# Slot factors before features, slot loads before the factors' transfers, and other ticks for the splits of weights

## The chip, the cores and the metric

The kernel runs on one NeuronCore of a Trainium2 chip. The metric is the device time of one execution in microseconds, as the median over several executions. The engines are TensorE (PE in the profile; PEld is its loading of weights), VectorE (DVE), ScalarE (ACT), GpSimd (POOL) and SyncE (SP), which here only issues transfers. ScalarE issues a few transfers too. Each engine works through its own instructions in the order in which they are written and waits on semaphores.

## The reference

One block of attention with a memory, then two feed-forward layers, all in 32-bit floating point:

```python
scores = causal(q @ k.T / sqrt(D));  a = softmax(scores);  local = a @ v     # B=4, H=8, S=576, D=64
q_p = elu(q) + 1
mem_out = (q_p @ M_prev) / (q_p @ z_prev + 1e-6)
x = sigmoid(beta) * mem_out + (1 - sigmoid(beta)) * local                    # then to 2304 x 512
h = x @ w_in                # 512 x 2048
x = (0 if h <= -1, h if h >= 1, else (h + 1)**2 / 4) @ w_out
h = x @ w_in2;  out = max(0.01 * h, h) @ w_out2
```

## The kernel before

**Slots.** The 32 heads make 16 pairs, and each pair is done in two parts of its queries, so there are 32 slots. A slot goes through three stages, one per step n: it is `front` in step n, `back` in step n+1, `last` in step n+2. As front: TensorE makes the scores of two heads (L480), VectorE takes the row maxima (`row_max`, L904, L905), ScalarE the exponentials (`exps`, L662), and TensorE the memory product from the features phi (L516), which ScalarE copies out (`memory_out`, L678). The features of slot n are made one step ahead: `least_q` (min(q,0), VectorE, L951), `phi_exponent` (ScalarE, L713), `phi_sum` (VectorE, L956). As back: `turn_sums` (L563) transposes the reciprocal sums, `transposes` (L531) the weights, `plain_weights` copies them out (ScalarE L683 for the first head, VectorE L911 for the second), `plain_values` (L544) multiplies them with v, `plain_sum` (L917) copies the result.

**Factors.** The softmax sums and the memory norms are to be spread over partitions. SyncE cuts the norms out of the memory product (`cut_norms`, L341, L342), VectorE forms the reciprocals and multiplies them with the gates (`factors`, L938, L940, L942; the last increments rn_gated), `send_norms` (L349) and `send_sums` (L355) write them to DRAM, and `spread_factors` (L365, two transfers) reads them back, broadcast over 64 partitions each, once both have landed. GpSimd then scales the memory part (`scale_memory`, L1141) and adds it up (`finish`, L1147, L1149); in the last step of the opening VectorE does this (L1017 to L1023). ScalarE and VectorE split the finished slot into a high and a low part (`split_slot`, L820, L1052), which are the X of the first layer.

**Weights.** First weights come as 512 KB units of two 128x512 slices (`wa`), second ones likewise (`wb`). Of each, ScalarE makes the high part (L799 and L804 for a unit, L809 and L812 for a slice), GpSimd the low part of the first weights (`split_first` L1192, `split_weights` L1197), VectorE that of the second ones (`split_second` L1042, `split_weights` L1047). Each 32-bit product of the two layers is three matmuls of such parts (L607 to L609 in `hidden`, L629 to L631 in `output`).

**Order.** Steps 0 to 5 are the opening: each engine has a function `opening(n)` with its instructions in a fixed order. From step 6 on time is counted in ticks, eight per step; tick (n, k) is tick k of step n. Each engine has a function `slot(n, k)` with what it does for the slots in that tick, and around it the feed-forward units: a unit U is two slices of hidden values for 256 tokens. On TensorE `hidden(0)` stands at (5, 6) and (5, 7), `hidden(1)` at (6, 0) and (6, 1), `output(0)` at (6, 4) and (6, 5); from then on two ticks of `hidden(U+1)` and two of `output(U)` take turns. The table `WEIGHTS_AT` gives the tick at which slice f of the weights is split, on ScalarE, VectorE and GpSimd alike. In a tick the split stands behind `slot(n, k)` and, on VectorE and ScalarE, behind the unit's own steps. VectorE's `plain_weights` of the second head is at (n, 4), `plain_sum` at (n, 6), `factors` at (n, 7); GpSimd's `scale_memory` is at (n, 7) and `finish` at (n+1, 0). `hidden(U)` waits for the slice's low first weights, `output(U)` for its low second weights.

**Loads.** SyncE loads the rows of slot n+2 in step n of the opening (`load_qkm`, L329, 384 KB), then the v of slot n+1 (`load_v`, L334, 192 KB); `store_tail` (L373) writes 32 KB of the finished slot. Even and odd slots have different places. ScalarE loads units 0 to 2 of the first layer's weights (`load_first` L791, `load_second` L794), SyncE the later ones (L415, L418).

## Time and profile before

| | us |
|---|---|
| median of the runs (3: 1041.58 to 1043.38) | 1042.03 |
| the profiled execution | 1044.11 |
| its span, first to last instruction | 1042.3 |
| TensorE busy | 1019.0 |
| ScalarE, GpSimd, VectorE busy | 531.2, 426.6, 424.9 |
| mean granted clock of TensorE, share of full speed | 0.995 |

The page's busy shares are averages over the whole span. The opening takes about the first 53 us, the stage in which slots and the first layer run together the next ones, and then come pure feed-forward stretches. In the timeline, the time in brackets is how long the engine had stood idle before the instruction, and what released it. The ends of matmuls are modelled, so a group of matmuls overlaps the next one by a little.

### The profile page before, as it was taken

How to read it: one execution, taken by the hardware profiler on the slowest of the kernel's cores; microseconds unless marked ns; L12 is line 12 of the kernel's file. 1: busy time of each engine (PE TensorE's matmuls, PEld its weight loads, DVE VectorE, ACT ScalarE, POOL GpSimd, SP SyncE). 2: the span in 40 equal slices, each digit the busy share in tenths (PEclk: the TensorE clock that was granted, in tenths of full speed). 3: DMA queues.
4: the chain of work that ended last, by engine and by line, in shares of the span. 5: the costliest groups of instructions: out<-in, count | busy, mean ns of one | idle time of the engine just before them, and what ended most of it. 6: DMA issues, size and time to landing. Idle time of an engine off the chain costs nothing.

```text
span 1042.3 us, 18210 instructions
## 1 busy us (share of the span) xinstructions
PE 1019.0 (98%) x7008; PEld 921.3 (88%) x7008; DVE 424.9 (41%) x1082; ACT 531.2 (51%) x1153; POOL 426.6 (41%) x380
## 2 busy tenths in 40 slices
PE   6799999999999999999999999999999999999997
PEld 4589999999999999999999999888888888888896
DVE  6667656655555555555531237211121221211111
ACT  5578777767676766767643457222222222322221
POOL 2367746465546445464432258322222222222221
PEclk9899999999999999999999999999999999999999
DMA  5565222322322322232201056000100100100010
GB/s 137 156 176 178 51 85 63 79 63 69 88 58 61 84 66 69 75 63 64 68 19 42 21 182 220 4 21 1 61 21 1 61 21 1 39 22 0 1 42 20
DMA packets 81638, 66.44 MB, mean 64 GB/s; under 512 B 52816, under 2 KB 71184, under 8 KB 81552
## 3 DMA queue, kind: packets, MB, share of 16 engines
q1 hardware_dynamic: 80688, 62.14, 22.0%
q10 hardware_dynamic: 864, 3.15, 1.0%
q8 instruction: 55, 0.90, 0.4%
q14 instruction: 31, 0.25, 0.1%
HBM read 54.53 MB, written 10.66 MB: 63 GB/s over the span
## 4 chain that ended last, share of the span: by engine, by line
PE 89%; issue 2%; ACT 2%; DMA 2%; DVE 2%; POOL 1%; SPq 0%; POOLq 0%; DVEq 0%; ACTq 0%
PE Hp L607 13%; PE Hp L609 12%; PE Hp L608 12%; PE Yp L629 7%; PE Yp L630 6%; PE Yp L631 6%; PE At L635 6%; PE At L637 6%; PE At L636 6%; PE At L556 5%; PE At L531 4%; PE At L480 4%; PE At L516 2%; ACT prob L662 1%; DMA Rh_raw<-short 1%
## 5 line engine op out<-in xcount | busy, mean ns | idle before, releaser
L1202 POOL TENSOR_TENSOR Gl<-Gl_raw,Gh 128x512 fp32r<-128x512 f32 x144 | 192.3, 1336 | 429.9 <-ACT Gh L850 429.7
L607 PE MATMUL Hp<-Xh,WAh 128*128 128x256 f32 (+1 forms) x704 | 217.7, 309 | 1.1 <-POOL WAl L1197 1.1
L608 PE MATMUL Hp<-Xl,WAh 128*128 128x256 f32 (+1 forms) x704 | 212.6, 302 | 0.0
L609 PE MATMUL Hp<-Xh,WAl 128*128 128x256 f32 (+1 forms) x704 | 212.6, 302 | 0.0
L1068 DVE TENSOR_TENSOR Gl_raw<-Hp,Gl_raw 128x512 f32<-128x512 f32 x72 | 49.8, 691 | 296.9 <-ACT Gl_raw L842 296.9
L629 PE MATMUL Yp<-Gh,WBh 128*128 128x256 f32 x576 | 169.8, 295 | 0.1
L630 PE MATMUL Yp<-Gl,WBh 128*128 128x256 f32 x576 | 162.6, 282 | 0.0
L631 PE MATMUL Yp<-Gh,WBl 128*128 128x256 f32 x576 | 162.5, 282 | 0.0
L842 ACT ACTIVATE Gl_raw<-Hp 128x512 f32<-128x512 f32 x72 | 43.1, 598 | 229.7 <-PE Hp L609 229.7
L607 PEld LDWEIGHTS Hp<-Xh,WAh 128*128 128x128 f32 x704 | 134.1, 190 | 10.4 <-issue 1.9
L850 ACT ACTIVATE Gh<-Gl_raw 128x512 fp32r<-128x512 f32 x144 | 91.0, 632 | 100.1 <-DVE Gl_raw L1068 52.2
L608 PEld LDWEIGHTS Hp<-Xl,WAh 128*128 128x128 f32 x704 | 134.3, 191 | 5.0
L609 PEld LDWEIGHTS Hp<-Xh,WAl 128*128 128x128 f32 x704 | 134.2, 191 | 5.0
L629 PEld LDWEIGHTS Yp<-Gh,WBh 128*128 128x128 f32 x576 | 109.8, 191 | 5.5 <-issue 4.7
L630 PEld LDWEIGHTS Yp<-Gl,WBh 128*128 128x128 f32 x576 | 110.0, 191 | 0.0
L631 PEld LDWEIGHTS Yp<-Gh,WBl 128*128 128x128 f32 x576 | 109.8, 191 | 0.0
L662 ACT ACTIVATE prob<-prob,negmax 128x320 f32<-128x320 f32 (+2 forms) x160 | 87.8, 550 | 28.0 <-DVE negmax L905 28.0
L635 PE MATMUL At<-WBh,Gh 128*128 128x512 f32 x256 | 99.6, 389 | 0.0
L636 PE MATMUL At<-WBl,Gh 128*128 128x512 f32 x256 | 99.6, 389 | 0.0
L637 PE MATMUL At<-WBh,Gl 128*128 128x512 f32 x256 | 99.6, 389 | 0.0
L1070 DVE SCALAR_TENSOR_TENSOR Gl_raw<-Gl_raw,Hp 128x512 f32<-128x512 f32 x72 | 49.4, 686 | 101.7 <-ACT Gl_raw L846 101.7
L844 ACT ACTIVATE Gl_raw<-Hp,half 128x512 f32<-128x512 f32 x72 | 49.2, 683 | 63.2 <-PE Hp L609 63.0
(149 smaller groups left out, 1968.4 us busy)
## 6 DMA issues: line engine op xcount, KB each, us to landing
raw<-long SPq DMA_DIRECT2D x16, 480.0 KB, 4.6
WAl_raw<-w_in SPq DMA_DIRECT2D x13, 512.0 KB, 5.1
WBl_raw<-w_out SPq DMA_DIRECT2D x13, 512.0 KB, 3.7
Vs_raw<-vv SPq DMA_DIRECT2D x16, 320.0 KB, 3.4
yT_scratch<-xraw SPq DMA_DIRECT2D x9, 512.0 KB, 3.9
prob<-yT_scratch SPq DMA_DIRECT2D x9, 512.0 KB, 4.7
raw<-short SPq DMA_DIRECT2D x11, 384.0 KB, 4.3
bc<-rn_scratch SPq DMA_DIRECT2D x32, 128.0 KB, 2.9
```

The lines of the kernel that those rows point to most:

```text
L607: pe.matmul(h, WAh[:, f, j, :], xh, start=(j == 0), stop=False)
L608: pe.matmul(h, WAh[:, f, j, :], xl, start=False, stop=False)
L609: last = pe.matmul(h, WAl[:, f, j, :], xh, start=False, stop=(j == DT - 1))
L629: pe.matmul(y, WBh[:, f, w], gh, start=(f == 0 and j % 2 == 0), stop=False, skip_group_check=True)
L630: pe.matmul(y, WBh[:, f, w], gl, start=False, stop=False, skip_group_check=True)
L631: last = pe.matmul(y, WBl[:, f, w], gh, start=False, stop=(f == FT - 1), skip_group_check=True)
L635: pe.matmul(y, gh[:, w], WBh[:, f, :], start=(f == 0), stop=False)
L636: pe.matmul(y, gh[:, w], WBl[:, f, :], start=False, stop=False)
L637: last = pe.matmul(y, gl[:, w], WBh[:, f, :], start=False, stop=(f == FT - 1))
L662: sc.activation(p, p, ACT.Exp, scale=-1.0, bias=negmax[:, h, i:i + 1], accum_out=rn[:, col[h]:col[h] + 1]).then_inc(p_exp, 1)
L850: sc.activation(Gh[:, U % 2, :], act[:, U % 2, :], ACT.Copy).then_inc(g_hi, 1)
L1202: gp.tensor_tensor(Gl[:, U % 2, :], act[:, U % 2, :], Gh[:, U % 2, :].bitcast(F32), ALU.subtract).then_inc(g_lo, 1)
```

## The change

It does five things. (1) In `opening(0)` VectorE does `factors(0)` before `phi_sum(1)` and not behind it, and in `opening(1)` GpSimd waits for rn_gated of slot 0 before `split_first(0)`. (2) In openings 0 to 3 SyncE issues `load_qkm(front + 2)` ahead of `spread_factors(back)` and not behind it; in openings 4 and 5 the order stays. (3) ScalarE's `load_second(1)` moves from opening 3 to opening 5. (4) In opening 5 ScalarE does `split_slot(3)` and the issues of the three loads before `split_first(1)`. (5) `WEIGHTS_AT` gives the slices 4 to 15 other ticks; slices 6, 10 and 14 are split at (n, 6), and there GpSimd's `scale_memory` waits for that split's semaphore first.

```diff
--- before.py
+++ after.py
@@ -106,7 +106,7 @@
 OTHER_BANKS = 6
 
 
-WEIGHTS_AT = {((G0 + 1 + 2 * i) // 8, (G0 + 1 + 2 * i) % 8): 4 + i for i in range(12)}
+WEIGHTS_AT = {(6, 4): 4, (6, 5): 5, (6, 6): 6, (7, 1): 7, (7, 2): 8, (7, 5): 9, (7, 6): 10, (8, 1): 11, (8, 2): 12, (8, 5): 13, (8, 6): 14, (9, 1): 15}
 
 LOAD_WEIGHTS_AT = {(6, 1): 3, (6, 5): 4, (7, 1): 5, (7, 5): 6, (8, 1): 7}
 
@@ -401,9 +401,12 @@
                 if back is not None:
                     send_sums(back)
                 cut_norms(front)
+                if n < OPENING - 2:
+                    load_qkm(front + 2)
                 if back is not None:
                     spread_factors(back)
-                load_qkm(front + 2)
+                if n >= OPENING - 2:
+                    load_qkm(front + 2)
                 load_v(front + 1)
                 if last is not None:
                     store_tail(last)
@@ -768,10 +771,11 @@
                 if n > 0:
                     exps(front, 0)
                 if n == OPENING - 1:
-                    split_first(1)
                     split_slot(last)
+                    load_second(1)
                     load_first(2)
                     load_second(2)
+                    split_first(1)
                 if n > 0:
                     phi_exponent(front + 1)
                 exps(front, 1)
@@ -781,8 +785,6 @@
                     split_slot(last)
                 if n == 2:
                     load_first(1)
-                if n == 3:
-                    load_second(1)
                 if n == OPENING - 1:
                     split_second(1)
 
@@ -998,10 +1000,13 @@
                 if n == OPENING - 1:
                     split_slot(last)
                 least_q(front + 1)
+                if n == 0:
+                    factors(front)
                 phi_sum(front + 1)
                 if back is not None:
                     plain_sum(back)
-                factors(front)
+                if n > 0:
+                    factors(front)
                 if last is not None and n < OPENING - 1:
                     split_slot(last)
                 if n == OPENING - 1:
@@ -1168,11 +1173,15 @@
                         gp.wait_ge(f_lo, split_before(coming + 1))
                     else:
                         gp.wait_ge(g_lo, (8 * n + 6 - G0) // 4 + 1)
+                    if (n, 6) in WEIGHTS_AT:
+                        gp.wait_ge(wa_lo, WEIGHTS_AT[n, 6] + 1)
                     scale_memory(back)
 
             def opening(n):
                 front, back, last = stage(n)
                 if n == 1:
+
+                    gp.wait_ge(rn_gated, 1)
                     split_first(0)
                 if last is not None and n < OPENING - 1:
                     if last == 0:
```

## Rows read from the trace of the kernel before

**Rows 1.** The page of the kernel before: busy time and share; one costly group.
```profile
PE 1019.0 (98%) x7008; PEld 921.3 (88%) x7008; DVE 424.9 (41%) x1082; ACT 531.2 (51%) x1153; POOL 426.6 (41%) x380
...
L607 PE MATMUL Hp<-Xh,WAh 128*128 128x256 f32 (+1 forms) x704 | 217.7, 309 | 1.1 <-POOL WAl L1197 1.1
```

**Rows 2.** Engines by stretch: busy us (instructions), then granted clock, DMA share, GB/s.
```profile
24.00:36.00 12.00, 10.58 (x73) 8.20 (x71) 7.33 (x33) 8.91 (x33) 6.01 (x8) 1.00 0.46 128
...
44.00:46.00 2.00, 0.66 (x10) 0.52 (x6) 1.32 (x4) 1.78 (x8) 0.00 (x0) 0.90 0.07 25
46.00:52.00 6.00, 5.67 (x20) 4.21 (x21) 5.01 (x25) 3.27 (x10) 0.00 (x0) 0.50 0.68 170
```

**Rows 3.** The chain of waits over 12 to 70 us: start, us, what.
```profile
12.18 2.07 DVE rnr L942
...
31.27 3.15 DMA rn_scratch<-rt
...
35.84 7.47 DMA Rh_raw<-short
...
48.06 2.75 PE At L531 x12
50.82 2.96 PE At L544 x12
```

**Rows 4.** Timeline, 10 to 56 us: start, us, engine, line, instruction, [idle before <-releaser].
```profile
10.79 0.49 DVE L956 SCALAR_TENSOR_TENSOR phi<-Rh_raw,phi 128x320 f32<-128x320 f32 x1 [1.14 <-ACT phi L713]
...
11.68 0.18 DVE L938 TENSOR_TENSOR rnr<-rn,rn_tiny 128x16 f32<-128x16 f32 x1 [0.39 <-DMA rn<-mem]
11.86 2.34 POOL L1192 TENSOR_TENSOR WAl<-WAl_raw,WAh 128x1024 fp32r<-128x1024 f32 x1 [9.12 <-ACT WAh L799]
...
14.16 0.48 DVE L905 CUSTOM_DVE_ANT_0 prob<-Hp,mask 128x320 f32<-128x320 f32 x1
...
14.29 0.37 PE L563 MATMUL At<-ident,rnr 128*6 128x128 f32 x1 [3.42 <-DVE rnr L942]
...
22.04 0.17 DVE L942 TENSOR_TENSOR rnr<-rnr,rn_gate 128x16 f32<-128x16 f32 x1
...
53.43 2.40 POOL L1192 TENSOR_TENSOR WAl<-WAl_raw,WAh 128x1024 fp32r<-128x1024 f32 x1 [11.13 <-DVE Xl L1052]
...
54.07 2.11 DVE L956 SCALAR_TENSOR_TENSOR phi<-raw,phi 128x320 f32<-128x320 f32 x1 [0.54 <-ACT phi L713]
```

**Rows 5.** Timeline of all engines, 36 to 50 us.
```profile
36.39 0.42 ACT L820 ACTIVATE Xh<-PTl_raw 128x256 fp32r<-128x256 f32 x1 [0.97 <-POOL PTl_raw L1149]
...
36.74 0.81 PE L516 MATMUL At<-phi,raw 64*128 64x320 f32 x4
...
43.33 0.33 DVE L951 TENSOR_SCALAR phi<-Rh_raw 128x320 f32<-128x320 f32 x1 [3.08 <-DMA Rh_raw<-short]
...
46.63 1.44 PE L516 MATMUL At<-phi,Rh_raw 64*128 64x320 f32 x4
...
48.37 1.01 DVE L1017 TENSOR_TENSOR PTl_raw<-mem,PTl_raw 64x320 f32<-64x320 f32 x2
```

**Rows 6.** Timeline: TensorE in slot 6, GpSimd's last split of first weights.
```profile
68.21 1.30 PE L544 MATMUL At<-PTh_raw,xraw 128*128 128x320 f32 x6 [1.63 <-DVE PTh_raw L911]
...
115.62 1.71 POOL L1197 TENSOR_TENSOR WAl<-WAl_raw,WAh 128x512 fp32r<-128x512 f32 x1
```

**Rows 7.** DMA issues at 19.9, 34.5, 36.4, 37 and 50.5 us: KB, us to landing.
```profile
Rh_raw<-short SPq DMA_DIRECT2D x1, 384.0 KB, 4.1
...
bc<-rn_scratch SPq DMA_DIRECT2D x2, 160.0 KB, 3.3
...
WBl_raw<-w_out ACTq DMA_DIRECT2D x1, 512.0 KB, 7.1
...
left_scratch<-PTl_raw SPq DMA_DIRECT2D x1, 32.0 KB, 7.2
...
WAl_raw<-w_in ACTq DMA_DIRECT2D x1, 512.0 KB, 3.6
```

## The prediction

> **What bounds the kernel now.** I read the page first: TensorE is busy for 98% of the span [rows 1]. So a change can win only where TensorE stands still or runs slowly, or where an earlier stage delays it. The granted clock by stretch shows one such place: over 46 to 52 us the mean is 0.50, the 1.2 GHz level, after 2 us in which TensorE was busy for 0.66 us; over 24 to 36 us, busy for 10.6 of 12, it is 1.00 [rows 2]. Then I followed the chain of waits through the opening (slots 0 to 5, written out one by one). It leaves TensorE most visibly at two spots: a 128x16 multiplication on VectorE that takes 2.07 us, and the load of slot 5's rows, issued at 35.84 and landed 7.47 us later [rows 3]. The timelines of the engines say what each spot waits for and what is next in line. After the opening TensorE stands still twice more where the change reaches: 1.63 us before 68.21, for a copy on VectorE that is queued behind a split of weights [rows 6], and 1.1 us for a split on GpSimd that ends at 117.3 [rows 1, 6]. From there on its work is the same in both kernels.
>
> I carry the times of the trace of before, and say at each step how much earlier the new kernel is.
>
> **1. Slot 0's factors first, GpSimd's split behind them.** GpSimd's split of 128x1024 runs from 11.86 for 2.34 us; VectorE's L942 starts at 12.18 and ends at 14.25, just behind it, where the same instruction takes 0.17 us in slot 1 [rows 3, 4]. TensorE waits 3.42 us for it, goes on at 14.29 and starts memory(1) at 14.6 [rows 4]. Now factors(0) stands ahead of phi_sum(1), and GpSimd waits for rn_gated. The factors start at 11.68 as now, for they wait for slot 0's cuts; L942 takes 0.17 and ends at 12.35. phi_sum(1), 0.49 us, is queued right behind it. VectorE starts a following instruction 0.08 us before the end of L942 (14.16 against 14.24), GpSimd comes by the semaphore after the end [rows 4], so I take phi_sum(1) to be first: it ends at 12.8, and memory(1), which waits for it, starts at 12.85. Gain 14.6 - 12.85 = 1.75 us. What is queued behind the new wait on GpSimd is the split and then the scaling of slot 0, which waits for the spread of slot 0 anyway. split_second(0) on VectorE waits until the split's end at 15.2 and is done by 16.4 with its 1.2 us, before the transposes end. If GpSimd came first, phi_sum(1) would end at 15.2 and 0.6 us were lost: the other end of this term.
>
> **2. The load of slot 5.** In opening 3 SyncE waits 3.15 us for the sums of slot 2 to land (34.4), issues two spreads and only then this load [rows 3]. ScalarE adds 512 KB of second weights at 36.40, which land 7.1 us later [rows 7]. Now the load goes out behind the cuts, at 32.8, in the time in which SyncE only waits, and the 512 KB are gone from here. Uncrowded such a load took 4.1 us (slot 3's) [rows 7], so it is there by 37.5. VectorE's copy before it ends at 40.25; least_q(5) then starts there instead of at 43.33, where it had idled 3.08 us [rows 5]. This moves the exponentials, factors(4) and TensorE's next step by 3.05 us, to 43.3. TensorE has then idled some 0.3 us and not 1.34 of 2 us as in [rows 2], so I take the clock to stay at the 2.4 GHz level: memory(5) takes 0.81 instead of 1.44 us [rows 5], and the twelve transposes, 2.75 us at the low level [rows 3], shrink in about that ratio, to 1.7. They end at 46.2 (before: 50.8).
>
> What is late next: finish(3) on VectorE (it starts at 48.37; 2.05 us for its four instructions, the first two 1.01 [rows 5]) waits for the spread of slot 3. That waits for slot 3's sums, issued at 38.5; by slot 2's 3.15 us they land at 41.6, two spreads follow by 42.3 and land 3.3 us after issue, at 45.6 [rows 3, 7]. finish(3) runs 45.6 to 47.65, the copy of the second head's weights (0.82) to 48.5. TensorE has done the first head of plain_values(4) at 47.4, waits 1.1 us and ends at 49.75, where before it ended at 53.8 [rows 3]. Gain 4.05 us.
>
> **3. The order in opening 5.** ScalarE splits slot 3 until 48.15, issues three loads (about 1.3 us), splits the first weights of unit 1 until 50.45 and has phi_exponent(6) at 50.9. GpSimd starts split_first(1) at 50.5, so phi_sum(6) is shut out, as at 54.07, where L956 took 2.11 us beside the same split [rows 4]. It ends at 53.3, plain_sum(4) at 53.8, scores(6), which need it, start at 53.9. TensorE has done hidden(0) at 52.65: 1.25 us lost. The cover that goes is GpSimd's own wait for x_lo: it held this split until 53.43 [rows 4], and hidden(0) lay over it. The other end is 0, if VectorE comes first.
> load_second(1) is issued here at 48.2, first in its queue. There 512 KB took 3.6 us in this opening and 7.1 in opening 3 [rows 7]; I take 4.3, as nearer to the first: landed at 52.5. ScalarE asks for it at 52.2. By the durations of before, Gl of unit 0 is there at 60.5, and TensorE comes to output(0) at 61.0: cover 0.5 us.
>
> **4. Splits at other ticks.** At (6,3) VectorE's split of a slice stands ahead of plain_weights(5), and TensorE waits 1.63 us for that copy [rows 6]. At (6,4) it stands behind it. Gain 1.65; lost again if the slices came too late, but hidden(2) asks for slice 4 at 66.5 in these times and by ScalarE's order it is ready at 65.9. Afterwards each queue has the same work in another order. The split at (n,6) stands before factors on VectorE and before the scaling on GpSimd, and can push row_max(n+1) by 0 to 0.5 us; from row_max hangs the row of work that ends with the split of 115.62, 1.71 us [rows 6]. I take 0.3 us lost, between 0 and 1.2.
>
> **Sum.** 1.75 + 4.05 - 1.25 + 1.65 - 0.3 = 5.9 us. The profiled execution took 1044.11 (span 1042.3): 1038.2 after. The median of the runs shown is 1042.03: **1036.1**.
>
> **Rivals.**
> (a) GpSimd wins the race in step 1: phi_sum(1) ends at 15.2, gain 5.9 - 2.35 = 3.55, time 1038.5. Against: the 0.08 us above. The Trainium skill (SBUF, Who interferes with whom) has it that the order of issue alone decides who is shut out, and for a whole instruction; the trace agrees on the length, by the 2.07 us.
> (b) The weights moved to opening 5 land late: after 7.1 us [rows 7] they are there at 55.3, ScalarE stands 2.8 us, unit 0 and row_max(6) move, and output(0) comes 1.2 to 2.2 us later: 1037.3 to 1038.3. For: 0.5 MB more in one crowd; against: nothing is ahead of it in its queue.
> (c) The clock falls anew, as TensorE now stands 1.1 and 1.25 us close together. Six us at half rate cost 3: time 1039.1. Against: it does most of its work between them, as in the stretch of 1.00 in [rows 2].
> (d) Slower: the spreads behind the loads. A write of 32 KB behind the loads took 7.2 us to land, a spread ahead of one 3.3 [rows 7]. The spreads of slots 0 to 2 now stand behind 384 KB. If each takes 7.2, GpSimd's finish comes 3.9 us later in openings 2, 3 and 4. ScalarE splits the finished slot in its fixed order (it waits 0.97 us already in opening 3 [rows 5]) and has 2.9, 0.8 and 1.2 us before TensorE is hit: 1.0 + 3.1 + 2.7 = 6.8 us. With gaps of 3 us the clock falls in them as it does now, 3 us more: time 1036.1 + 9.8 = 1045.9. It decides from 3 us of delay in each. Against: the loads go out 1.5 to 3 us ahead of the spreads, in SyncE's waiting time. The Trainium skill (DMA: Bandwidth & Descriptors, Queues, rings and completion order) says that each DMA engine takes the descriptors of one queue in order; by that, too, the spreads come last.
> (e) The move does nothing as the load isn't what opens slot 5: excluded by VectorE's 3.08 us [rows 5].
>
> **Chances.** Forecast 0.52, (a) 0.12, (b) 0.19, (c) 0.09, (d) 0.08. Range 1033.5 to 1040.5: the low end has steps 3 and 4 without their losses and 1 us of other waits gone, the high end (b) and (c) together. What this kernel's timing can tell from no change is 0.2%, 2.1 us. Faster by more than that: 0.84; within: 0.09 (half of (c) and some of (b) with it); slower: 0.07, nearly all of (d).
>
> **What would show it.** Right: L942 of slot 0 at 0.17 us and TensorE on at 12.4; slot 5's load issued near 31 and no wait of VectorE for it; granted clock 1.00 from 40 to 60 us; no wait of TensorE for VectorE's copy in slot 6; and, for step 3, phi_sum(6) at over 2 us with a wait of TensorE before scores(6). Wrong: a spread over 5 us, ScalarE waiting for GpSimd in openings 2 to 4, a stretch of 0.50, or over 1.5 us before output(0).

## The result, and the profile after

The changed kernel takes 1041.56 us (median of 20 runs, 1040.77 to 1043.51), the kernel before 1042.89 us (20 runs, 1040.79 to 1045.25). The ratio is 0.9986, with a 95% interval of 0.998 to 0.9993. So the change does make the kernel faster, but by 0.14%, 1.3 us between the medians, where 5.9 us had been predicted. 1041.56 lies above the range of 1033.5 to 1040.5: the prediction was wrong.

The two profiled executions say the same a little louder: 1041.97 us against 1044.11, with spans of 1040.2 and 1042.3 us. Of the 5.9 us, 2.1 are there.

The page of the kernel after, its first lines and one costly group (line, engine, operation, count, busy us and mean ns, idle us before it and what ended most of it):

```profile
span 1040.2 us, 18213 instructions
...
PE 1018.9 (98%) x7008; PEld 921.0 (89%) x7008; DVE 426.5 (41%) x1082; ACT 531.1 (51%) x1153; POOL 424.9 (41%) x380
...
L632 PE MATMUL Yp<-Gh,WBh 128*128 128x256 f32 x576 | 169.9, 295 | 2.0 <-POOL Gl L1211 2.0
```

TensorE's busy time is what it was in [rows 1]. The L632 line is the first hint: 2.0 us of idle time in front of the output product, ended by GpSimd's L1211 (the low part of `Gl`). In the trace of before TensorE goes from its transposes to this product in 0.1 us (63.74 to 63.85), but only just. These are rows of the kernel before, the second transfer of slot 4's factors (issued at 51.99) and what hangs on it:

```profile
bc<-rn_scratch SPq DMA_DIRECT2D x1, 160.0 KB, 6.7
...
62.44 1.36 POOL L1202 TENSOR_TENSOR Gl<-Gl_raw,Gh 128x512 fp32r<-128x512 f32 x1
...
63.85 0.39 PE L629 MATMUL Yp<-Gh,WBh 128*128 128x256 f32 x1
```

The factors land at 58.65, `Gl` ends at 63.80 and TensorE starts at 63.85. So in the kernel before this spread was already late, and `Gl` had nothing to spare: a TensorE that comes earlier waits, unless the spread comes earlier by as much.

Engines by stretch of the kernel after: the stretch, its length, busy us (instructions) of PE, PEld, DVE, ACT and POOL, then granted clock, DMA share, GB/s:

```profile
36.00:52.00 16.00, 13.95 (x93) 11.00 (x93) 12.47 (x54) 12.44 (x38) 6.42 (x6) 1.00 0.63 161
...
60.00:62.00 2.00, 0.41 (x3) 0.41 (x4) 1.21 (x2) 1.66 (x4) 1.54 (x2) 1.00 0.09 19
62.00:64.00 2.00, 2.00 (x13) 1.80 (x13) 1.24 (x2) 1.97 (x5) 0.45 (x1) 0.67 0.04 3
64.00:66.00 2.00, 2.00 (x7) 1.73 (x6) 1.98 (x2) 2.00 (x5) 1.71 (x2) 0.50 0.45 138
66.00:68.00 2.00, 2.00 (x15) 1.80 (x14) 2.00 (x2) 0.59 (x2) 2.00 (x3) 0.97 0.87 229
```

The stretch of 0.50 at 46 to 52 us [rows 2] is gone: over 36 to 52 the mean is 1.00. But a new one has opened at 62 to 66, behind a stretch of 2 us in which TensorE was busy for 0.41 us. The pattern of [rows 2] has moved by 16 us.

Timeline of the kernel after: start, us, engine, line, instruction, [idle before it <- what ended that]. These are the instructions that answer to [rows 3 to 6], and the ones that nobody had on the list:

```profile
12.48 0.17 DVE L944 TENSOR_TENSOR rnr<-rnr,rn_gate 128x16 f32<-128x16 f32 x1
12.57 0.48 DVE L958 SCALAR_TENSOR_TENSOR phi<-Rh_raw,phi 128x320 f32<-128x320 f32 x1
...
12.71 0.38 PE L566 MATMUL At<-ident,rnr 128*6 128x128 f32 x1 [1.93 <-DVE rnr L944]
12.79 2.48 POOL L1201 TENSOR_TENSOR WAl<-WAl_raw,WAh 128x1024 fp32r<-128x1024 f32 x1 [10.05 <-DVE rnr L944]
...
32.77 1.79 POOL L1146 TENSOR_TENSOR PTl_raw<-mem,PTl_raw 64x320 f32<-64x320 f32 x2 [6.87 <-issue]
33.50 0.49 DVE L919 COPY xt<-At 128x320 f32<-128x320 f32 x1 [0.68 <-DMA left_scratch<-xt]
...
34.92 0.61 DVE L944 TENSOR_TENSOR rnr<-rnr,rn_gate 128x16 f32<-128x16 f32 x1
...
35.68 0.27 PE L566 MATMUL At<-ident,rnr 128*6 128x128 f32 x1 [1.53 <-DVE rnr L944]
...
42.71 0.27 PE L566 MATMUL At<-ident,rnr 128*6 128x128 f32 x1 [0.32 <-DVE rnr L944]
...
47.36 1.30 PE L547 MATMUL At<-PTh_raw,Vs_raw 128*128 128x320 f32 x6 [0.69 <-DVE PTh_raw L913]
...
49.28 2.40 POOL L1201 TENSOR_TENSOR WAl<-WAl_raw,WAh 128x1024 fp32r<-128x1024 f32 x1 [7.44 <-ACT WAh L801]
49.51 2.53 DVE L958 SCALAR_TENSOR_TENSOR phi<-raw,phi 128x320 f32<-128x320 f32 x1 [1.63 <-ACT phi L716]
...
52.53 1.30 PE L483 MATMUL At<-raw 64*128 64x320 f32 x12 [0.95 <-issue]
...
56.62 1.81 POOL L1146 TENSOR_TENSOR bc<-mem,bc 64x320 f32<-64x320 f32 x2 [4.94 <-issue]
...
61.59 0.39 PE L632 MATMUL Yp<-Gh,WBh 128*128 128x256 f32 x1 [2.01 <-POOL Gl L1211]
```

Read from the top: the multiplication of slot 0 takes 0.17 us and not 2.07, phi_sum(1) gets in ahead of GpSimd's split, and TensorE goes on at 12.71 and not 14.29. At 35.68 it waits 1.53 us for the factors, where it had waited about 0.9. VectorE is late with them for two reasons: it waits 0.68 us for `store_tail`'s write of 32 KB (33.50), and then L940 and L944 of the factors take 0.56 and 0.61 us, where e5, a kernel of the experiments below, has 0.18 for both, with GpSimd's scaling and adding, which begin at 32.77, now beside them. At 42.71 (46.33 before) the wait is 0.32. At 49.51 phi_sum(6) takes 2.53 us beside GpSimd's split, and TensorE waits 0.95 for it at 52.53. Apart from slot 3's wait, this is much as predicted. Then GpSimd idles 4.94 us before its scaling at 56.62, `Gl` of the first unit comes behind that, and TensorE stands 2.01 us.

What GpSimd waits for at 56.62 is a DMA. DMA issues of the kernel after in a window of 0.3 us around 47.5 and of 0.03 us around 26.1 and 31.8 (tile, queue, operation, KB each, median us from issue to landing; each window also lists what ScalarE issues beside it):

```profile
WAl_raw<-w_in ACTq DMA_DIRECT2D x1, 512.0 KB, 6.2
WBl_raw<-w_out ACTq DMA_DIRECT2D x1, 512.0 KB, 8.9
bc<-rn_scratch SPq DMA_DIRECT2D x1, 160.0 KB, 8.9
...
PTl_raw<-rn_scratch SPq DMA_DIRECT2D x1, 160.0 KB, 6.6
...
Rh_raw<-short SPq DMA_DIRECT2D x1, 384.0 KB, 3.6
```

`bc` is the second spread of slot 4's factors. It is issued at 47.6 and lands 8.9 us later, at 56.5. The same spread took 6.7 us in the kernel before, with two loads of ScalarE's issued beside it (50.46 and 50.83) and not three; the spreads of [rows 7], slot 2's, took 3.3 with none. So it was issued 4.4 us earlier and landed only 2.2 us earlier. ScalarE has issued its three loads of 512 KB at 46.6, 47.0 and 47.5, and they land at 50.5, 53.2 and 56.3. `PTl_raw` is the second spread of slot 1, issued at 26.1 beside a 512 KB load that ScalarE issued at 25.9: 6.6 us, landed at 32.65; GpSimd starts at 32.77 in the timeline. The last line is slot 5's load, now ahead of the spreads: 3.6 us and in time.

**Where the gain goes**, by the start of the same product of TensorE in the two traces (before minus after, in us):

| start of | before | after | gain |
|---|---|---|---|
| turn_sums, slot 0 | 14.29 | 12.71 | 1.58 |
| turn_sums, slot 2 | 29.34 | 27.85 | 1.49 |
| turn_sums, slot 3 | 36.54 | 35.68 | 0.86 |
| scores, slot 5 | 43.35 | 41.09 | 2.27 |
| turn_sums, slot 4 | 46.33 | 42.71 | 3.62 |
| plain_values, slot 4 (its end) | 53.78 | 48.66 | 5.12 |
| scores, slot 6 | 56.68 | 52.53 | 4.15 |
| output, first unit | 63.85 | 61.59 | 2.26 |
| plain_values, slot 5 (its end) | 69.50 | 67.05 | 2.46 |
| output near 120 us | 119.50 | 117.37 | 2.13 |

The last line is the gain of the span. At 48.7 us the kernel is 5.1 us ahead; 15 us later it is 2.3 ahead.

### The profile page after: what moved, and what is told of

It is laid out like the page before. It is cut to its first block, busy times and chain, and to the rows that moved or that the text cites. A ratio compares the mean times of both kernels' runs of the same rounds, so it can differ in the third digit from the quotient of the medians.

```text
span 1040.2 us, 18213 instructions
## 1 busy us (share of the span) xinstructions
PE 1018.9 (98%) x7008; PEld 921.0 (89%) x7008; DVE 426.5 (41%) x1082; ACT 531.1 (51%) x1153; POOL 424.9 (41%) x380
## 4 chain that ended last, share of the span: by engine, by line
PE 88%; POOL 1%; issue 0%; DVE 0%; POOLq 0%; ACT 0%
PE Hp L610 13%; PE Hp L611 12%; PE Hp L612 12%; PE Yp L632 7%; PE Yp L633 6%; PE Yp L634 6%; PE At L638 6%; PE At L639 6%; PE At L640 6%; PE At L559 5%; PE At L534 4%; PE At L483 4%; PE At L519 1%; PE Yp L638 1%; PE Yp L639 1%; PE Yp L640 1%
## 5 line engine op out<-in xcount | busy, mean ns | idle before, releaser
L1211 POOL TENSOR_TENSOR Gl<-Gl_raw,Gh 128x512 fp32r<-128x512 f32 x144 | 191.4, 1329 | 429.8 <-ACT Gh L852 429.7
L632 PE MATMUL Yp<-Gh,WBh 128*128 128x256 f32 x576 | 169.9, 295 | 2.0 <-POOL Gl L1211 2.0
L632 PEld LDWEIGHTS Yp<-Gh,WBh 128*128 128x128 f32 x576 | 109.9, 191 | 7.4 <-issue 4.7
L665 ACT ACTIVATE prob<-prob,negmax 128x320 f32<-128x320 f32 (+2 forms) x160 | 87.8, 550 | 30.7 <-DVE negmax L907 30.7
```

The source lines that it names most:

```text
L632: pe.matmul(y, WBh[:, f, w], gh, start=(f == 0 and j % 2 == 0), stop=False, skip_group_check=True)
L665: sc.activation(p, p, ACT.Exp, scale=-1.0, bias=negmax[:, h, i:i + 1], accum_out=rn[:, col[h]:col[h] + 1]).then_inc(p_exp, 1)
L1211: gp.tensor_tensor(Gl[:, U % 2, :], act[:, U % 2, :], Gh[:, U % 2, :].bitcast(F32), ALU.subtract).then_inc(g_lo, 1)
```

## The experiments

Theory: what is missing was lost to transfers of ScalarE's queue. Its loads of 512 KB, 1.5 MB of them within a microsecond in opening 5, stretch the spreads that SyncE issues beside them; GpSimd's scaling, `Gl` and TensorE come late, and the clock falls. Rivals: the slot's load ahead of the spreads in SyncE's own queue does it (rival (d) of the prediction); the new ticks; or GpSimd's split of 2.4 us itself. All ratios are to the kernel before, run on the same chip in the same set.

**e1: the two loads of unit 2 later.**

```diff
 # ScalarE, opening(5)
                     load_second(1)
-                    load_first(2)
-                    load_second(2)
                     split_first(1)
...
                 exps(front, 1)
...
                 if n == OPENING - 1:
+                    load_first(2)
+                    load_second(2)
                     split_second(1)
```

> The changed kernel with the two loads of the third unit's weights issued by ScalarE at the end of opening 5 and not before its split of first weights; the second unit's load stays where it is. Theory A (the 1.5 MB of weights ahead of slot 4's spread hold it back: it lands 8.9 us after issue, GpSimd's finish and then Gl of unit 0 come late, TensorE stands 2.0 us before output(0), the clock falls and plain_values(5) takes 3.6 us instead of 2.4): the second spread lands under 6 us after issue, no wait over 0.3 us before output(0), no stretch at 0.50, plain_values(5) 2.4 us; some 3 us less than the changed kernel, ratio to the kernel before about 0.996. Theory B (GpSimd is late because its split of 128x1024 and its fixed order hold it, not the spread): the spread lands earlier but Gl of unit 0 ends at 61 or later as now, ratio 0.9985 to 0.999.

Measured: 1041.28 us, ratio 0.9974 [0.9965, 0.9984]; span 1037.8. The edit did not do what it was meant to. Timeline and DMA issues of this kernel:

```profile
45.49 0.34 ACTq L796 DMA_DIRECT2D WBl_raw<-w_out  x1
45.93 1.06 ACT L801 ACTIVATE WAh<-WAl_raw 128x1024 fp32r<-128x1024 f32 x1
46.81 0.33 ACTq L793 DMA_DIRECT2D WAl_raw<-w_in  x1
46.89 0.45 ACT L716 ACTIVATE phi<-phi 128x320 f32<-128x320 f32 x1
47.18 0.45 ACTq L796 DMA_DIRECT2D WBl_raw<-w_out  x1
47.25 0.55 ACT L665 ACTIVATE prob<-prob,negmax 128x320 f32<-128x320 f32 x1
...
59.18 0.39 PE L632 MATMUL Yp<-Gh,WBh 128*128 128x256 f32 x1 [1.72 <-POOL Gl L1211]
```

```profile
bc<-rn_scratch SPq DMA_DIRECT2D x1, 160.0 KB, 7.2
...
PTl_raw<-rn_scratch SPq DMA_DIRECT2D x1, 160.0 KB, 4.2
```

In the code the loads now stand behind the split of 1.06 us, phi_exponent (L716) and one more call of exponentials (L665), and they still leave at 46.81 and 47.18, before the exponentials have begun. So ScalarE hands a transfer out before the activations written ahead of it have run; how far ahead it can do so, no run shows. The crowd was nearly the same: the second spread took 7.2 us, and TensorE again stood 1.72 us before output. What this run was faster by came from elsewhere: in opening 2 ScalarE's load left at 26.2, 1.0 us after the second spread of slot 1 and not 0.15 us before it; that spread took 4.2 us instead of 6.6, and at turn_sums of slot 3 the kernel was 2.46 us ahead and not 0.86. The code of opening 2 is the same in both; this execution drew the better order. That speaks for the theory: the same load, issued 1.2 us later as seen from the spread, and 1.6 us between the two traces. The timed runs of e1 (0.9974) are a warning all the same: they are as good as those of e5 below (0.9972), which has no crowd.

**e5: ScalarE's loads moved to SyncE's queue, behind the spreads.** In openings 2, 4 and 5 the loads of units 1 and 2 go out as the last transfers of SyncE.

```diff
 # SyncE, end of opening(n); the four loads leave ScalarE's opening
                 send_norms(front)
+                if n == 2:
+                    first_weights(1)
+                if n == 4:
+                    second_weights(1)
+                if n == 5:
+                    first_weights(2)
+                    second_weights(2)
```

> The changed kernel with ScalarE's loads of weights for units 1 and 2 moved into SyncE's queue: the first weights of unit 1 behind opening 2, the second ones behind opening 4, those of unit 2 behind opening 5, so that each stands behind the spreads of its opening. Moving the issue on ScalarE by one place had left slot 4's second spread at 7.2 us, since it was issued between two of the loads. Theory A (a spread issued together with 512 KB of ScalarE's lands late, and TensorE pays for slot 1's and slot 4's): both spreads of slots 1 and 4 land under 4.5 us after issue, GpSimd begins slot 4's scaling right after its split at about 50, TensorE waits under 0.3 us before output(0), granted clock 1.00 to 80 us; 5 us earlier than before at 117 us, ratio 0.9955 +- 0.001. Theory B (the amount of data in the opening sets it, in whichever queue): spreads still over 5.5 us, or other transfers late in their place, ratio 0.998.

Measured: 1040.22 us, ratio 0.9972 [0.9962, 0.9981]; span 1037.1. DMA issues of this kernel near 47.55 (the second spread of slot 4) and 46.88 (the first), and its engines by stretch:

```profile
bc<-rn_scratch SPq DMA_DIRECT2D x1, 160.0 KB, 3.6
...
bc<-rn_scratch SPq DMA_DIRECT2D x1, 160.0 KB, 3.0
```

```profile
58.00:70.00 12.00, 11.19 (x87) 10.37 (x87) 10.09 (x15) 7.54 (x16) 8.23 (x7) 1.00 0.52 188
```

The spreads take 3.0 and 3.6 us, as in [rows 7]. `bc` is there at 51.1 and not at 56.5, TensorE doesn't stand before output, the clock stays at 1.00 over 58 to 70 us, and the kernel is 6.34 us ahead at output and 7.98 at the end of plain_values(5): somewhat more than steps 1, 2 and 4 of the prediction come to without their losses (1.75 + 4.05 + 1.65 = 7.45). Here SyncE's own queue carries all loads, slot 5's ahead of the spreads, and nothing is late. So rival (d)'s mechanism, a load of 384 KB ahead of the spreads in their own queue, is not what holds them up. What e5 doesn't tell is whether the other queue matters or only the moment: in it each 512 KB load either leaves after the spreads or, like the one of 42.4, is nearly done when they go out. No run puts 512 KB right ahead of a spread in SyncE's queue. Behind that point 2.8 us are lost again, which is the subject of e7 and e9.

**e10: only unit 2's loads to SyncE**, behind opening 5; unit 1's stay on ScalarE.

```diff
 # SyncE, end of opening(n)
+                if n == 5:
+                    first_weights(2)
+                    second_weights(2)
 # ScalarE, opening(5)
                     load_second(1)
-                    load_first(2)
-                    load_second(2)
```

> The changed kernel with only unit 2's weights moved from ScalarE to SyncE behind opening 5; unit 1's loads stay on ScalarE where the change has them. It separates the two late spreads. Theory A (slot 4's late spread costs the 2.0 us before output(0) and the clock): the second spread of slot 4 lands within 5 us, no wait over 0.5 us before output(0) and no 0.50 after 58 us, while slot 1's second spread is still at 5 to 6.6 us; ratio 0.9970 to 0.9975, 1 to 1.5 us less than the change. Theory B (slot 1's spread was what counted): ratio as the change, 0.9985.

Measured: 1040.79 us, ratio 0.9968 [0.9957, 0.9979]; span 1039.1. DMA issue and timeline of this kernel:

```profile
bc<-rn_scratch SPq DMA_DIRECT2D x1, 160.0 KB, 6.0
```

```profile
59.72 0.39 PE L641 MATMUL Yp<-Gh,WBh 128*128 128x256 f32 x1 [0.30 <-POOL Gl L1218]
```

One load of 512 KB in the crowd instead of three: the spread takes 6.0 us (3.6 with none in e5, 8.9 and 7.2 with three), it lands at 54.5, 2 us earlier than in the kernel of the change, the stand before output is 0.30 us, and the clock reads 1.00 over 58 to 70. In this execution there was a stretch of 0.72 over 36 to 42, behind a wait of 1.73 us in opening 3: beside unit 1's first load, still on ScalarE, `store_tail`'s write of 32 KB took 6.9 us, and VectorE waited 1.35 us for it. It was only 0.75 us ahead at turn_sums(3). Of all the experiments this one is the plainest on opening 5: its interval lies below that of the change (0.9957 to 0.9979 against 0.998 to 0.9993).

**e2: the old ticks** in the changed kernel.

```diff
-WEIGHTS_AT = {(6, 4): 4, (6, 5): 5, (6, 6): 6, (7, 1): 7, (7, 2): 8, (7, 5): 9, (7, 6): 10, (8, 1): 11, (8, 2): 12, (8, 5): 13, (8, 6): 14, (9, 1): 15}
+WEIGHTS_AT = {((G0 + 1 + 2 * i) // 8, (G0 + 1 + 2 * i) % 8): 4 + i for i in range(12)}
```

> The changed kernel with the table of ticks for the splits of weights as before. Theory A (the new ticks took away 1.6 us before plain_values(5), which the fallen clock hides in part): the second half of plain_values(5) starts 1 to 1.6 us later than in the changed kernel and TensorE stays that much later up to 115 us; ratio to the kernel before 0.9995 to 1.0. Theory B (the new ticks only reorder; what they win in slot 6 they give back in slots 7 to 9): same time as the changed kernel, 0.9985 +- 0.0005.

Measured: 1041.88 us, ratio 0.9983 [0.9974, 0.9993]; span 1039.5. Timeline of this kernel, the wait that the new ticks were to remove:

```profile
65.53 0.81 PE L547 MATMUL At<-PTh_raw,xraw 128*128 128x320 f32 x2 [1.34 <-DVE PTh_raw L913]
```

It is back, with 1.34 us. (The granted clock of this execution was 0.60 over 37 to 41 us, so it came to slot 6 with 2.67 us and not 4.15; before output it waited 0.41 us.) But from there to 117 us this kernel loses nothing (2.66 us ahead before scores(7), 2.75 at the end), and its time can't be told from that of the change (0.9983 and 0.9986). Step 4 of the change is worth nothing that can be measured here.

**e7 and e9: the ticks where nothing else is late.** e6 and e7 stand on e5 and have one more wait on GpSimd (`gp.wait_ge(phi_done, n + 2)` ahead of split_first(1), so that phi_sum(6) goes first). e7 takes e6's kernel and gives it the old ticks; e9 gives it the old ticks but for slice 4, which goes from (6,3) to (6,4).

```diff
 # e6: GpSimd, opening(5)
                     gp.wait_ge(x_lo, last + 1)
+                    gp.wait_ge(phi_done, n + 2)
                     split_first(1)
 # e9, against e7
-WEIGHTS_AT = {((G0 + 1 + 2 * i) // 8, (G0 + 1 + 2 * i) % 8): 4 + i for i in range(12)}
+WEIGHTS_AT = {(6, 4): 4, (6, 5): 5, (6, 7): 6, (7, 1): 7, (7, 3): 8, (7, 5): 9, (7, 7): 10, (8, 1): 11, (8, 3): 12, (8, 5): 13, (8, 7): 14, (9, 1): 15}
```

> The same, and GpSimd's second split of 128x1024 also waits for phi_sum(6). Theory A (VectorE is shut out by GpSimd's split for 2.5 us and TensorE waits for the copy behind it before scores(6)): phi_sum(6) takes 0.5 us instead of 2.5, the wait of 1 us before scores(6) goes, and 1 us is won on the kernel with the loads on SyncE, ratio 0.9945. Theory B (the split of GpSimd, now 0.7 us later, holds hidden(1) or slot 4's scaling instead): no difference to it.

> The kernel with both, but the ticks of the splits as before the change. With no late spread and a clock that holds, this shows what the new ticks are worth. Theory A: TensorE waits 1.3 to 1.6 us for the copy of slot 5's weights again and stays that much later than in the kernel with both. Theory B: the new ticks give it back in slots 7 to 9 (they lost 0.3 to 0.5 us between 90 and 105 us in the changed kernel): under 0.8 us later at 117 us.

> The kernel with the loads on SyncE, phi_sum(6) ahead of GpSimd's split and the ticks of before, but slice 4 alone split at (6,4) and not at (6,3). Theory A (only this one of the twelve ticks wins, the 1.8 us wait for slot 5's copy; the others put splits ahead of slot 5's plain_sum and of factors, which cost 0.8 us before scores(7) and 0.3 to 0.5 us each before hidden): no wait before plain_values(5)'s second half, none before scores(7), TensorE 1 to 1.8 us earlier at 115 us than with all old ticks, some 7 us earlier than before; ratio about 0.9955. Theory B (whatever slot 6 wins is lost again before scores(7), since the splits of slices 4 and 5 now lie together on GpSimd and VectorE): a wait of 0.8 us before scores(7), ratio as with the old ticks, 0.997.

Measured: e6 1040.62 us, 0.9974 [0.9964, 0.9985], span 1039.4; e7 1039.84 us, 0.9969 [0.9959, 0.9978], span 1036.6; e9 1039.38 us, 0.9959 [0.9946, 0.9971], span 1036.3. e9 has the lowest ratio of the study, some 4 us below the kernel before; its interval overlaps those of e7 and e10. By the profile e7 is 5.93 us ahead at output, 5.58 behind plain_values(5) and 5.66 at the end; e9 is 5.13, 6.80 and 5.95. Timeline of e7 around slot 6:

```profile
60.49 1.34 DVE L1060 TENSOR_TENSOR WBl<-WBl_raw,WBh 128x512 fp32r<-128x512 f32 x1 [1.20 <-ACT WBh L822]
62.62 1.30 PE L560 MATMUL At<-PTh_raw,xraw 128*128 128x320 f32 x6 [1.78 <-DVE PTh_raw L921]
```

and of e9:

```profile
62.86 1.36 DVE L1060 TENSOR_TENSOR WBl<-WBl_raw,WBh 128x512 fp32r<-128x512 f32 x1 [0.35 <-ACT WBh L822]
64.14 1.58 DVE L966 SCALAR_TENSOR_TENSOR phi<-Rh_raw,phi 128x320 f32<-128x320 f32 x1
65.65 1.77 DVE L1060 TENSOR_TENSOR WBl<-WBl_raw,WBh 128x512 fp32r<-128x512 f32 x1
67.34 0.48 DVE L927 COPY PTl_raw<-At 128x320 f32<-128x320 f32 x1
67.92 1.30 PE L496 MATMUL At<-Rh_raw 64*128 64x320 f32 x12 [0.80 <-issue]
```

In e7 the split stands ahead of the copy (L921, which starts at 61.75) and TensorE waits 1.78 us for that. In e9 the split stands behind the copy, and so ahead of phi_sum(7), the next split and plain_sum(5), which ends at 67.82. TensorE had done hidden at 67.12 and goes on at 67.92: 0.80 us of the 1.78 are given back. That is the price of the move that the prediction had not seen. In the kernel of the change the same queue ends at 68.95, but TensorE is so late that it asks for it only at 71.3. The other ticks of the change cost more: e5 has the same 0.81 us, then 0.34 and 0.47 before products of `hidden` at 74.6 and 93.1, which GpSimd's `WAl` ends, and shorter ones, and ends at 5.17 us; e9, without them, ends at 5.95.

e6's added wait could not be told from nothing: e5 had no stand before scores(6) in its trace either, though its phi_sum(6) took 2.48 us, and e6's profiled execution had the clock at 0.50 over 12 to 17 us and 0.72 over 36 to 42, so it is 3.43 us ahead at scores(6) where e5 is 5.99.

**e11: the spreads ahead of the slot's load again**, in e7's kernel.

```diff
 # SyncE, opening(n)
                 cut_norms(front)
-                if n < OPENING - 2:
-                    load_qkm(front + 2)
                 if back is not None:
                     spread_factors(back)
-                if n >= OPENING - 2:
-                    load_qkm(front + 2)
+                load_qkm(front + 2)
```

> The kernel with the loads on SyncE, phi_sum(6) ahead of GpSimd's split and the ticks of before, but with SyncE's spreads ahead of the slots' loads again in all openings. It takes the second part of the change away where nothing of ScalarE's crowds the transfers. Theory A (what made slot 5's load late was SyncE's wait for slot 2's sums and what stood behind it): slot 5's rows land 3 us later, at some 39 to 40, VectorE waits for them up to 0.5 us, ratio 0.997 to 0.998. Theory B (the 512 KB of ScalarE beside it was all): no wait for the rows, the spreads land 0.5 to 1 us earlier, and the time is that of the kernel with the loads ahead or up to 0.5 us less.

Measured: 1039.99 us, ratio 0.9967 [0.9953, 0.998]; span 1038.1. Timeline of this kernel:

```profile
43.22 0.27 PE L576 MATMUL At<-ident,rnr 128*6 128x128 f32 x1 [1.75 <-DVE rnr L949]
```

Slot 5's load is issued at 34.8 and takes 4.8 us, and not 7.5 as in [rows 3], since no load of ScalarE's is beside it. It lands at 39.6, VectorE waits 0.69 us for it, and TensorE waits 1.75 us for slot 4's factors (43.22; in e7 it is there at 41.74), and the clock doesn't fall. So with ScalarE's loads gone, the order on SyncE is worth 1.4 us in the profiles (e7 5.66, e11 4.25 us ahead at the end), and nothing that the timed runs can tell (0.9969 and 0.9967). Of the growth between turn_sums(3) and scores(6), 3.8 us in e7 (1.77 to 5.58), 2.8 are there in e11 (1.36 to 4.18) without the load's new place: so in these two traces most of step 2's term is had by keeping the 512 KB away from slot 5's load.

**e3: load_second(1) in opening 3 again**, the rest of the change kept.

```diff
 # ScalarE
                     split_slot(last)
-                    load_second(1)
                     load_first(2)
...
+                if n == 3:
+                    load_second(1)
```

> The changed kernel with the second unit's second weights loaded in opening 3 again. Theory A (512 KB less in opening 5's crowd): slot 4's second spread lands 2 us earlier than in the changed kernel, TensorE's wait before output(0) shrinks from 2.0 us to under 0.5, while slot 5's load, now issued ahead of it, still lands before VectorE asks for it; ratio to the kernel before 0.996 to 0.998. Theory B (the load in opening 3 was what made slot 5's load late, wherever that is issued): VectorE waits over 1 us for slot 5's rows again and TensorE's clock falls near 46 us; ratio 0.999 to 1.001.

Measured: 1042.51 us, ratio 0.9991 [0.9981, 1.0001]; span 1041.5. The stand before output is gone (under 0.25 us), with two loads beside slot 4's spread (6.4 us) instead of three. But in this execution slot 1's second spread took 6.7 us and the write of 32 KB behind it 7.3, for which VectorE waited 2.02 us; TensorE came to turn_sums(3) at 37.16 after 2.72 us of idle time, and the clock was 0.57 over 38 to 42. It ends 0.80 us ahead. So undoing the part that hurt at output helps there and is not a better kernel.

**e4 and e8: part 1 alone, and all but part 1.**

```diff
 # e4, VectorE and GpSimd, against the kernel before (e8 takes out just this)
                 least_q(front + 1)
+                if n == 0:
+                    factors(front)
                 phi_sum(front + 1)
...
-                factors(front)
+                if n > 0:
+                    factors(front)
...
                 if n == 1:
+                    gp.wait_ge(rn_gated, 1)
                     split_first(0)
```

> The kernel before with the first part alone: slot 0's factors ahead of phi_sum(1), GpSimd's split waiting for them. Theory A (the gain is passed on through the opening, since the late load is issued by SyncE after sums that come earlier too): TensorE at plain_values(4) and at output(0) 1.0 to 1.5 us earlier than before, ratio 0.9987 to 0.999. Theory B (it is taken up by the wait for slot 5's load or for the spread in opening 5): no more than 0.3 us earlier at output(0), ratio 1.000.

> The changed kernel without its first part: factors(0) behind phi_sum(1) again and GpSimd's split without the wait. The first part alone gave 0.9984, as much as the whole change. Theory A (the other parts bring and take the same: the stall before slot 5 goes, the stall before output(0) with a fallen clock comes): ratio 1.000 +- 0.001, TensorE 0 to 1 us earlier than before at 117 us. Theory B (the gains overlap, each alone would be worth as much): ratio 0.998 to 0.999.

Measured: e4 1041.98 us, ratio 0.9984 [0.9974, 0.9995], span 1039.3; e8 1043.97 us, ratio 1.0014 [1.0005, 1.0022], span 1042.2. Engines by stretch of e4:

```profile
44.00:48.00 4.00, 4.00 (x19) 3.16 (x19) 3.70 (x22) 2.25 (x6) 0.00 (x0) 0.57 0.80 193
```

In e4 slot 5's load still lands late (issued at 34.95, 5.8 us) and the clock still falls, to 0.57 over 44 to 48, as in [rows 2]; the gain is part 1's and what this execution drew better. It is 1.26 us at turn_sums(3), 2.96 before scores(6) and 3.03 at the end.

Part 1 alone gives all that the whole change gives. The other parts together make the kernel slower by 0.14%, small, but the interval leaves 1 out. So what steps 2 and 4 win is taken back. How much of that is the crowd in opening 5, e8 doesn't tell: its spread of slot 4 took 7.8 us, but TensorE stood only 0.61 us before output. Its trace lost more elsewhere. It was 1.96 us behind at turn_sums(3), where slot 1's second spread took 7.2 us beside ScalarE's load, and lost 1.6 us with the new ticks between scores(7) and the end.

**e12: the kernel before once more**, as a control.

> The kernel before once more, for a second profile of it. Theory A (the profile that the prediction was made from lay high: its span of 1042.3 beside a median of some 1041 to 1041.7, because the clock fell near 46 us in that execution and need not in others): a span of 1040 to 1041.5, with TensorE at the end of slot 4's plain_values 0.5 to 2 us earlier. Theory B (every execution has the same waits): the same milestones within 0.3 us, span 1042.

Measured: 1043.61 us, ratio 1.0003 [0.9991, 1.0015]; span 1042.4. Its timeline and its engines by stretch:

```profile
38.46 0.27 PE L563 MATMUL At<-ident,rnr 128*6 128x128 f32 x1 [2.00 <-DVE rnr L942]
...
51.63 1.30 PE L544 MATMUL At<-PTh_raw,Vs_raw 128*128 128x320 f32 x6 [1.85 <-DVE PTh_raw L911]
...
64.39 0.43 PE L629 MATMUL Yp<-Gh,WBh 128*128 128x256 f32 x1 [1.54 <-POOL Gl L1202]
```

```profile
44.00:52.00 8.00, 4.90 (x34) 3.50 (x33) 6.41 (x31) 5.44 (x17) 0.87 (x1) 1.00 0.55 123
64.00:68.00 4.00, 3.61 (x14) 3.25 (x15) 3.39 (x5) 2.82 (x7) 1.61 (x2) 0.57 0.09 19
```

The same code and the same span (1042.4 and 1042.3), but other waits. Slot 1's spread was late (7.1 us, beside ScalarE's load), and so was the load of slot 4's rows (6.5 us), for which VectorE waited 1.34 us; slot 5's load took 4.4 us and not 7.5, the clock stayed at 1.00 over 44 to 52, and it was the kernel before that stood 1.54 us before output for `Gl` and had its clock at 0.57 over 64 to 68. So the stand before output belongs to this kernel as well: it draws in each execution which transfer is late. Slot 4's second spread was late in both, though: 6.7 and 6.5 us beside two loads.

## Why the prediction was wrong

**Step 1 held**: TensorE goes on at 12.71 (12.4 said), the multiplication takes 0.17 us, phi_sum(1) is first, 1.58 us gained at turn_sums(0) and 1.48 at memory(1), where 1.75 was said. Rival (a), GpSimd first, did not happen. What was not foreseen is that 0.6 to 0.9 us of it is given back at slot 3 (0.86 us ahead): ScalarE's load in opening 2 makes the 32 KB write late, for which VectorE waits, and slot 1's spread (6.6 us), which pushes GpSimd's scaling beside VectorE's factors. e1 and e5, in whose traces that spread took 4.2 and 3.7 us, are 2.46 and 1.96 us ahead there.

**Step 2 held**: slot 5's load is there at 35.4, VectorE no longer waits for it, the clock stays at 1.00, memory(5) takes 0.81 us; the wait before the second head of plain_values(4) is 0.69 us where 1.1 was said. e11 puts a limit to the mechanism: with the 512 KB gone, the load in its old place takes 4.8 us and the clock holds too. From slot 3 to the end of plain_values(4) the gain grows by 4.26 us, against 4.05.

**Step 3, first paragraph, held**: phi_sum(6) takes 2.53 us beside the split, and TensorE waits 0.95 us before scores(6) where 1.25 was said.

**Step 3, second paragraph, is the step that failed.** It asked of the loads moved to opening 5 only whether they would themselves be in time, and found "cover 0.5 us" before output. load_second(1) was in time: issued at 46.6, landed in 3.9 us, for 4.3 said. But the step took `Gl` "by the durations of before" and put no price on what a third load of 512 KB does to the spread of slot 4, issued in the same microsecond: 8.9 us, where it had taken 6.7 beside two. In the kernel before that had left `Gl` no time to spare (0.1 us between TensorE's transposes and this product), so the 2.2 us count nearly whole. Behind the spread hang GpSimd's scaling, and behind that `Gl`. TensorE stood 2.01 us; the clock then fell to 0.50, and output(0) with plain_values(5) took 5.5 us from the first start to the last end, 4.0 us in e5 at 1.00. Together that is 1.9 + 1.4 = 3.3 us of the 3.8 that are missing between the two profiled executions. The rest is what was missing at slot 3 (0.9 us) less what steps 2 and 3 were better than said (0.5).

Rows with such a thing in them were there: the write of 32 KB that took 7.2 us [rows 7], and in the same trace slot 4's own spread. One of the prediction's signs of being wrong was "a spread over 5 us", and the kernel before had three of them (5.7 to 6.7 us), all beside ScalarE's loads. The prediction used the write as the price of standing behind loads in the same queue, in rival (d), and gave that 8 in 100. The mechanism was a late spread, as there, but with the wrong neighbour. Loads ahead of the spreads on SyncE did no harm: with them the spreads of e5 took 3.0 to 4.2 us. The harm came with the loads that ScalarE issues beside the spreads. The Trainium skill (DMA: Bandwidth & Descriptors, Queues, rings and completion order) says that each DMA engine takes turns between the queues that have work for it, one packet at a time. Slot 4's second spread agrees with that in kind: 3.6 us with no load beside it on ScalarE's queue (e5), 6.0 with one (e10), 6.4 to 6.7 with two (e3, e4, e12 and the kernel before), 7.2 to 8.9 with three. It isn't the number of loads alone: slot 1's second spread took 5.9 to 7.2 us where a single one was issued within 0.5 us of it, 4.2 and 4.6 where that came 1.0 us later (e1, e10), and 5.2 in e6 with none.

Rival (b), ScalarE standing for late weights, did not happen. (The range had room for less than it said: (b) and (c) together are 4.2 to 5.2 us by the prediction's own prices, so up to 1041.3, and it ended at 1040.5.) Of rival (c) the second half did: the clock fell anew, but behind the stand at output and not the two short ones that (c) named; those cost nothing in clock.

**Step 4 was mis-sized.** The wait of 1.63 us before plain_values(5) is gone as said (1.34 us of it come back in e2, 1.78 in e7). What was set against it, 0.3 us, left out that VectorE's queue behind the copy is plain_sum(5)'s own: where TensorE is not late, the move returns 0.80 us before scores(7) and the other new ticks 0.2 to 0.7 at a time later on, 2.8 us in all in e5. In the kernel of the change only 0.3 us show, because TensorE is late by 3.3 us for the other reason. The number came out as said and for a reason that the step didn't have.

**The base.** The prediction took every term from one execution, and from a slow draw: at 1044.11 us it is the fourth slowest of the 20 runs of the kernel before, while the profiled execution of e5 (1038.90) is the fastest of its ten. The 1042.03 that it subtracted from, a median of three, is 0.9 us below that of the 20. e12 shows that the fall of the clock at 46 us [rows 2], the like of which rival (c) put at 3 us, is not in every execution of the kernel before; another one pays for it elsewhere. So a removed wait gives in the median less than in the one trace it was read from: the change wins 2.1 us in the profiles and 1.3 in the medians, e5 5.2 and 2.7. By the medians the crowd is then only part of what was missing: without it (e5), or with one load of it in place of three (e10), 1.4 and 1.7 us come back of 4.6. The rest lies in slot 3, in the ticks of step 4 and in this base, and the runs don't part these cleanly.

**Open:** why e1, which keeps the crowd, times as well as e5; whether it is ScalarE's queue or any large load at that moment that crowds a spread; why this draws differently each time (which issue of SyncE and ScalarE comes first within a microsecond) is seen in the traces, and no run but e5 and those built on it takes ScalarE's part out; whether e6's wait is worth anything; whether e7 and e11 differ; and whether the 0.80 us before scores(7) can be had too (no kernel tried plain_sum(5) ahead of the splits).

## What to carry to other kernels

When a load is moved, ask of every small transfer that is under way at its new place, on any queue, who waits for it: a broadcast of 160 KB took 3.0 to 4.2 us with no such load beside it (e5) and 8.9 beside 1.5 MB that another engine had issued. Look for that same transfer in the trace of before: here it took 6.7 us already, and the stage behind it had nothing to spare. To put the big loads last in the queue of the small ones took the crowding away (e5), while to write them later in ScalarE's code did not (e1). And where one trace shows a wait that hangs on a transfer, profile the same kernel twice before its whole length is booked as gain, and see where the profiled execution lies among the timed ones.

## What the runs showed of the hardware

- ScalarE can issue a transfer ahead of activations written before it: in e1 the load of 46.81 leaves while the split that started at 45.93 still runs, and that of 47.18 ahead of the exponentials that it is written behind.
- An issue on SyncE takes 0.6 us, but it took 1.9 us (26.1 to 28.0) in the kernel after, where ScalarE issued one at 25.9. That is not a matter of ScalarE's issues alone: in e6, where ScalarE issues none there, it took 2.0 us (25.9 to 28.0).
- A stand of 2.0 us of TensorE, with 0.41 us busy in the stretch 60 to 62, was followed by granted clocks of 0.67 and 0.50 in the next two stretches, and by 0.97 after that. Stands of 0.7 and 0.95 us were followed by 1.00. The length of the stand doesn't decide it: in e11 one of 1.75 us and in e12 two of 1.85 and 2.00 us were followed by 1.00 too, and in e12 one of 1.54 us by 0.57.
- VectorE's 128x16 multiplication took 0.17 us alone, 2.07 beside GpSimd's split of 128x1024 in the kernel before, and 0.61 beside GpSimd's adding up of the memory part (L1152) in the kernel after.
- Near the start the granted clock doesn't tell the rate of the products: memory(1) takes 1.44 us at 13.1 and memory of slot 4 takes 0.81 at 42.9, both in stretches whose granted clock reads 1.00.
